# Scores of a level in one group over four banks, and attention units twelve slots apart, in a linear-attention and two-stage MLP kernel

**Profiler page.** The page is one execution under the profiler, slowest core; times in us unless marked ns, Lnnn a source line. Parts: engine busy times, 40 slices in busy tenths (PEclk is TensorE's granted clock), DMA queues, the critical chain, the costliest instruction groups (busy, mean ns, idle before and its releaser), DMA issues.

```text
span 1373.8 us, 26614 instructions
## 1 busy us (share of the span) xinstructions
PE 1346.9 (98%) x10589; PEld 1130.7 (82%) x10589; DVE 859.2 (63%) x1698; ACT 569.1 (41%) x1063; POOL 280.2 (20%) x270
## 2 busy tenths in 40 slices
PE   5899999999999999999999999999999999999999
PEld 5778788988878888878898888898887889888888
DVE  6874856985644975464787464497555478333385
ACT  1426256833233841414662323474231476111185
POOL 4767653014031002313001304000221000000000
PEclk7799999999999999999999999999999999999999
DMA  7497896866565656656655655655665465655552
GB/s 228 109 357 252 286 326 234 312 223 219 192 209 196 227 182 215 202 187 208 236 192 178 216 189 196 227 212 184 215 203 164 163 225 195 213 189 202 181 192 87
DMA packets 104682, 289.22 MB, mean 211 GB/s; under 512 B 9936, under 2 KB 64304, under 8 KB 104560
## 3 DMA queue, kind: packets, MB, share of 16 engines
q1 hardware_dynamic: 104128, 287.22, 62.3%
q10 hardware_dynamic: 432, 0.31, 0.1%
HBM read 242.61 MB, written 42.52 MB: 208 GB/s over the span
## 4 chain that ended last, share of the span: by engine, by line
PE 90%; DVE 6%; issue 2%; POOL 1%; DMA 1%; ACT 0%; DVEq 0%; SPq 0%; POOLq 0%; ACTq 0%
PE bank L742 15%; PE bank L743 13%; PE bank L744 13%; PE bank L767 9%; PE bank L768 9%; PE bank L769 9%; PE bank L793 4%; PE bank L791 4%; PE bank L792 4%; PE bank L633 3%; PE bank L691 1%; DVE RG L1265 1%; PE bank L611 1%; PE bank L663 1%; PE bank L653 1%
## 5 line engine op out<-in xcount | busy, mean ns | idle before, releaser
L967 ACT ACTIVATE HH<-GG 128x512 fp32r<-128x512 f32 x192 | 121.2, 631 | 630.5 <-PE bank L769 509.3
L742 PE MATMUL bank<-XB,RG 128*128 128x512 f32 x864 | 349.1, 404 | 3.5 <-DMA XB<-XS 3.1
L743 PE MATMUL bank<-XB,RG 128*128 128x512 f32 x864 | 340.0, 393 | 0.0
L744 PE MATMUL bank<-XB,RG 128*128 128x512 f32 x864 | 339.0, 392 | 0.0
L1215 DVE SCALAR_TENSOR_TENSOR GG<-bank,PB 128x512 f32<-128x512 f32 x192 | 133.4, 695 | 312.3 <-PE bank L744 312.0
L767 PE MATMUL bank<-HH,RG 128*128 128x512 f32 x576 | 224.3, 389 | 0.0
L768 PE MATMUL bank<-HH,RG 128*128 128x512 f32 x576 | 224.2, 389 | 0.0
L769 PE MATMUL bank<-HL,RG 128*128 128x512 f32 x576 | 224.0, 389 | 0.0
L1420 POOL TENSOR_TENSOR KU<-KU,TOT 128x256 f32<-128x256 f32 x80 | 62.2, 805 | 686.3 <-PE bank L633 686.3
L742 PEld LDWEIGHTS bank<-XB,RG 128*128 128x128 f32 x864 | 162.4, 188 | 44.4 <-issue 3.3
L744 PEld LDWEIGHTS bank<-XB,RG 128*128 128x128 f32 x864 | 162.5, 188 | 35.5
(11 more groups left out here) (121 smaller groups left out, 1687.6 us busy)
## 6 DMA issues: line engine op xcount, KB each, us to landing
RG<-scratch SPq DMA_DIRECT2D x240, 768.0 KB, 4.3
scratch<-RG SPq DMA_DIRECT2D x48, 768.0 KB, 5.3
VS<-vp SPq DMA_DIRECT2D x11, 768.0 KB, 6.1
WS<-w SPq DMA_DIRECT2D x32, 192.0 KB, 3.6
PB<-probs SPq DMA_DIRECT2D x6, 1024.0 KB, 6.9
AU<-qka SPq DMA_DIRECT2D x11, 512.0 KB, 5.4
R<-qka SPq DMA_DIRECT2D x11, 512.0 KB, 5.6
KU<-qka SPq DMA_DIRECT2D x11, 512.0 KB, 6.3
```

What stands on the lines that cost most here:

```text
L742: nc.tensor.matmul(out, w1(g, 0, kt), x_part(m, 0, kt), start=(kt == order[0]), stop=False)
L743: nc.tensor.matmul(out, w1(g, 0, kt), x_part(m, 1, kt), start=False, stop=False)
L744: last = nc.tensor.matmul(out, w1(g, 1, kt), x_part(m, 0, kt), start=False, stop=(kt == order[-1]))
L967: nc.scalar.activation(HH[:, h_slot(g)], GG[:, h_slot(g)], ACT.Copy).then_inc(high, 1)
```

**Timings so far.**

- median of three runs: 1375.36 us
- the profiled execution: its own span: 1373.8 us
- TensorE matmuls (PE), busy: 1346.9 us, 98%
- TensorE weight loads (PEld), busy: 1130.7 us, 82%
- VectorE (DVE), busy: 859.2 us, 63%
- ScalarE (ACT), busy: 569.1 us, 41%
- GpSimd (POOL), busy: 280.2 us, 20%
- share of the chain that ended last: PE 90%, DVE 6%, issue 2%
- mean granted TensorE clock: 0.987 of full speed

**Computes.**

```python
def attention(q, k, v, alpha):            # 4 batches, 8 heads, 768 tokens, head size 48
    for t in range(768):
        state = alpha[t, :, None] * state + outer(k[t], v[t])
        y[t] = q[t] @ state
    return y

x = attention(q, k, v, alpha)             # as (3072, 384)
p = probs / (probs.sum(-1) + 1e-9)        # (3072, 4)
for e in range(4):                        # w1 (4, 384, 1024), w2 (4, 1024, 384)
    x2 += p[:, e] * (relu(x @ w1[e]) @ w2[e])
h = x2 @ w_in                             # (384, 2048)
out = (h - tanh(h)) @ w_out               # (2048, 384)
```

**Change tried.** The two halves of a score level are issued as one group of products in one slot. That needs four banks instead of two: the two of `a_bank`, bank 7 (in the first MLP's slots after the fourth used by nothing else), and the one of the two `h_bank`s that the slot's own hidden values are not in. After a slot that lends a bank the next slot keeps its hidden bank. The `diagonal` also goes to the lent bank and bank 7. A unit has 15 steps instead of 17; units start at slots 5 and 17, and the second unit's `diagonal` (slot 17) follows the first unit's output products (`attend`, step 12) in the same slot. VectorE, ScalarE, GpSimd and the loads follow the new steps.

```diff
 RW = 4 * DM
-STEPS = 17
-STAGGER = 16
+FIRST_STEP = 5
+STAGGER = 12
+DIAGONAL, SCORES, TURN, DELTAS, STATES, CARRY, ATTEND, X_OUT, MOVE = 0, (2, 4, 6), 8, 9, 10, 11, 12, 13, 14
+STEPS = MOVE + 1
 
 SMALL = 0.25 ** 2
...
-    for u, first in ((2 * m + 2, 0), (2 * m + 3, STAGGER)):
+    for u, first in ((2 * m + 2, FIRST_STEP), (2 * m + 3, FIRST_STEP + STAGGER)):
         if u < UNITS and (u == AHEAD) <= s - first < STEPS:
             out.append((u, s - first))
     return out
+
+
+def slot_of(u, step):
+
+    return u // 2 - 1, FIRST_STEP + u % 2 * STAGGER + step
+
+
+def lent_to(m, s):
+
+    for u, step in units_at(m, s):
+        if step == DIAGONAL or step in SCORES:
+            return u, step
+    return None
+
+
+def turns_of_banks():
+
+    table, bank = [], 0
+    for m in range(NTB):
+        row = []
+        for s in range(SLOTS1):
+            row.append(bank)
+            if lent_to(m, s) is None:
+                bank = 1 - bank
+        table.append(row)
+    return table
+
+
+H_TURN = turns_of_banks()
+
+
+def last_in(m, s, n):
+
+    return max(x for x in range(s) if H_TURN[m][x] == n)
 
 
...
+        spare = bank[7]
 
         def sem(name):
             return ctx.enter_context(nc.semaphore(name))
@@ -357,10 +393,22 @@
             return engine.tensor_tensor(queries(u, level, 6), queries(u, level, 3),
                                         two[:, :, 1:2].to_broadcast([P, n, h]), ALU.mult)
 
+        def lent(u, step):
+            m, s = slot_of(u, step)
+            return h_bank[1 - H_TURN[m][s]]
+
         def fill_bank(u, k):
-            if u == AHEAD and k < 2:
-                return h_bank[k]
-            return bank[RING_ALONE * u + k % RING_ALONE] if u < AHEAD else a_bank[k % 2]
+            if u < AHEAD:
+                return bank[RING_ALONE * u + k % RING_ALONE]
+            if k < 2:
+                return h_bank[k] if u == AHEAD else (lent(u, DIAGONAL), spare)[k]
+            if k < 14 and (k - 2) % 4 < 2:
+                return (lent(u, SCORES[(k - 2) // 4]), spare)[k % 2]
+            return a_bank[k % 2]
+
+        def h2_bank(m, f):
+            n = 1 - H_TURN[m][SLOTS1 - 1]
+            return (h_bank[n], h_bank[1 - n], a_bank[0], a_bank[1])[f % 4]
...
 
             def attention(u, step):
                 nxt = follower(u)
-                if step == 4 and nxt is not None:
+                if step == SCORES[1] and nxt is not None:
                     sp.wait_ge(tabled[own(u)], tabs(u) + 1)
                     sp.wait_ge(keys_up[own(u)], ups(u) + 1)
                     sp.wait_ge(rotated[own(u)], ups(u) + 1)
                     load(AU[own(u)][:, :], nxt, 2, a_in[own(u)])
-                if step == 7 and nxt is not None:
+                if step == SCORES[1] + 1 and nxt is not None:
                     if u < AHEAD:
                         sp.wait_ge(filled[own(u)], filled_at(u, 3))
                     else:
                         sp.wait_ge(filled[own(u)], filled_at(u, 9))
                         sp.wait_ge(rotated[own(u)], ups(u) + 2)
                     load(R1[own(u)][:, 0:UW], nxt, 0, q_in[own(u)])
-                if step == 11 and nxt is not None:
+                if step == TURN + 1 and nxt is not None:
                     sp.wait_ge(filled[own(u)], filled_at(u, 15))
                     load(KU[own(u)][:, :], nxt, 1, k_in[own(u)])
-                if step == 15 and nxt is not None:
+                if step == ATTEND + 1 and nxt is not None:
                     sp.wait_ge(filled[own(u)], filled_at(u, 19))
                     load_values(nxt)
-                if step == 16:
+                if step == MOVE:
                     move(u)
 
...
+            def emptied(u, k):
+
+                n = turn_of(u)
+                if k < 2 or u < AHEAD and k < 14:
+                    pe.wait_ge(picked[own(u)], picks(u) + k + 1)
+                elif k < 14:
+                    pe.wait_ge(picked[own(u)], picks(u) + 2 + (k - 2) // 2 * 6 + 5 + k % 2)
+                elif k < 16:
+                    pe.wait_ge(laid[own(u)], 8 * n + 4 * (k - 13))
+                elif k < 18:
+                    pe.wait_ge(stated[own(u)], stated_at(u, states_in(u)))
+                else:
+                    pe.wait_ge(x_low[own(u)], 3 * n + (2 if k == 18 else 3))
+
+            def idle_bank(u, step):
+
+                m, s = slot_of(u, step)
+                pe.wait_ge(scaled, m * SLOTS1 + last_in(m, s, 1 - H_TURN[m][s]) + 1)
+
             def bank_free(u, k):
-                back = RING_ALONE if u < AHEAD else 2
-                if u == AHEAD and k < 2:
+                if u < AHEAD:
+                    if k >= RING_ALONE:
+                        emptied(u, k - RING_ALONE)
+                elif u == AHEAD and k < 2:
                     pe.wait_ge(stated[own(0)], stated_at(0, states_in(0)))
-                    return
-                if u == AHEAD and k < 4 or u < AHEAD and k < back:
-                    return
-                if k < 2 and u % 2 == 0:
-                    pe.wait_ge(diff_done, (u // 2 - 1) * SLOTS2 - 1 + k)
-                u0, k0 = (u, k - back) if k >= back else (u - 1, k - back + FILLS)
-                n = turn_of(u0)
-                if k0 < 2 or u0 < AHEAD and k0 < 14:
-                    pe.wait_ge(picked[own(u0)], picks(u0) + k0 + 1)
-                elif k0 < 14:
-                    pe.wait_ge(picked[own(u0)], picks(u0) + 2 + (k0 - 2) // 2 * 6 + 5 + k0 % 2)
-                elif k0 < 16:
-                    pe.wait_ge(laid[own(u0)], 8 * n + 4 * (k0 - 13))
-                elif k0 < 18:
-                    pe.wait_ge(stated[own(u0)], stated_at(u0, states_in(u0)))
+                elif k == 0:
+                    idle_bank(u, DIAGONAL)
+                elif k == 1:
+                    if u % 2 == 0:
+                        pe.wait_ge(y_out, TT * (u // 2 - 1))
+                    else:
+                        emptied(u - 1, 11)
+                elif k < 14 and k % 4 == 2:
+                    idle_bank(u, SCORES[(k - 2) // 4])
+                elif k == 3:
+                    if u == AHEAD:
+                        emptied(1, 19)
+                    else:
+                        emptied(u, 1)
+                elif k < 6:
+                    if u % 2:
+                        emptied(u - 1, k + 14)
+                    elif u == AHEAD:
+                        emptied(1, k + 13)
+                    else:
+                        pe.wait_ge(diff_done, (u // 2 - 1) * SLOTS2)
+                elif k < 14:
+                    emptied(u, k - 4)
                 else:
-                    pe.wait_ge(x_low[own(u0)], 3 * n + (2 if k0 == 18 else 3))
+                    emptied(u, k - 2)
 
             def crossed(u, c, k):
...
@@ -699,20 +776,17 @@
                     nc.tensor.matmul(out[:, 0:P], ident[:, :], ident[:, :], start=True, stop=True)
 
             def attention(u, step):
-                if step == 0:
+                if step == DIAGONAL:
                     diagonal(u)
-                if step in (1, 2):
-                    scores(u, 0, step - 1)
-                if step in (4, 5):
-                    scores(u, 1, step - 4)
-                if step in (7, 8):
-                    scores(u, 2, step - 7)
-                if step == 10:
+                if step in SCORES:
+                    scores(u, SCORES.index(step), 0)
+                    scores(u, SCORES.index(step), 1)
+                if step == TURN:
                     turn(u, 0)
                     turn(u, 1)
-                if step == 11:
+                if step == DELTAS:
                     deltas(u)
-                if step == 14:
+                if step == ATTEND:
                     attend(u, 0)
...
                         pe.wait_ge(x_low[own(u)], 3 * turn_of(u) + 3)
+                n = H_TURN[m][s]
                 if s >= 2:
-                    pe.wait_ge(scaled, m * SLOTS1 + s - 1)
+                    back = last_in(m, s, n)
+                    pe.wait_ge(scaled, m * SLOTS1 + back + 1)
+                    for x in range(back, s):
+                        if lent_to(m, x) and H_TURN[m][x] != n:
+                            u, step = lent_to(m, x)
+                            emptied(u, 0 if step == DIAGONAL else 2 + 4 * SCORES.index(step))
                 elif m:
                     pe.wait_ge(diff_done, (m - 1) * SLOTS2 + SLOTS2 - 3 + s)
                 else:
                     pe.wait_ge(picked[own(AHEAD)], picks(AHEAD) + s + 1)
-                first_product(m, g, h_bank[s % 2][:, :], x_moved=(s == 0))
+                first_product(m, g, h_bank[n][:, :], x_moved=(s == 0))
...
                 else:
-                    pe.wait_ge(scaled, (m + 1) * SLOTS1 - 1 + f)
-                first_product(m, g, h2_bank[f % 4][:, :], x_mixed=(f == 0))
+                    n = 1 - H_TURN[m][SLOTS1 - 1]
+                    pe.wait_ge(scaled, m * SLOTS1 + last_in(m, SLOTS1, n if f == 0 else 1 - n) + 1)
```

(52 more changed lines are left out.)

**Forecast.** TensorE, busy 98% of the span, was taken to bound the kernel. Removed switches (7.0 us) and a removed wait (1.6 us) summed to 8.6 us less: 1366.8 us, in a range of 1361.5 to 1373.5 us.

**After the run.** The kernel needs nearly the same time, 0.39% more.

The changed kernel takes 1380.34 us, median of four runs, against 1374.82 us for the kernel before in the same comparison: ratio 1.0039, 95% interval 1.0027 to 1.0051. It is slower, by 5.5 us, where 8.6 us less were forecast. The profiled execution spans 1379.4 us.

A forecast was written before the change was run, and what follows sets the result against it.

The forecast's parts named there:

- TensorE bounds the kernel, and a switch between large and small products costs 0.20 us, so 35 fewer give 7.0 us: On TensorE's chain: merged halves remove 30 switches, the second unit's diagonal five more, 0.20 us each, 7.0 us together.
- I count the products at their old pace: On TensorE: the products themselves were given no gain; only the 0.20 us on the next large product was counted.
- The diagonal behind the first unit's output saves another switch each: Second unit's diagonal, issued behind the first's output: five switches fewer, at 0.20 us each, within the 7.0 us.
- Unit 2's wait of 1.6 us for VectorE's picks goes: Unit 2's scores come six slots later, which should remove TensorE's 1.6 us of waiting for VectorE's picks.
- Two slots of 4.1 us hold the picks, the rotation and the scaling, 6.3 us: no stall: Between score levels: picks 2.6 us, rotation 2.35 us and scaling 1.3 us fit in two 4.1 us slots, without stall.
- The tightest place is slot 19, about a microsecond of slack: Slot 19's scores need the first unit's output banks, evicted behind the second's diagonal picks and first rotation; about 1 us slack.
- The strongest way to the other side: lent banks make TensorE wait at some 40 places, 16 us: Every level and diagonal: 0.4 us wait in 40 places, 16 us against 8.6 gained, 1383 us; chance of slower 0.07.

The follow-up runs named there:

- all four kernels that load the keys in time: The changed kernel with, in the first block, keys' load first (1372.09 us), all weights first (1394.4 us), weights first in slots 14 and 26 (1370.19 us), or first and third together (1370.37 us).

**Why the prediction was wrong.**

The main cause of the 5.5 us: in the first block of 512 tokens the queue that issues loads issued the next unit's keys 11 to 13 us later (147.1 us) than it does once the cause is removed (134.1 and 136.2 us). It stood behind weight transfers, those stood behind GpSimd, and GpSimd was preparing the next unit for 12.9 us. TensorE waited 11.5 us for the keys. With that load alone put ahead of the weight transfers of its slot, the kernel took 1372.1 us where the kernel before took 1376.2 (ratio 0.9967, interval 0.9955 to 0.9978). With one piece of weights moved ahead of the preparation in two slots, and nothing else, the kernel took 1370.2 us where the kernel before took 1376.4 (ratio 0.9953, interval 0.9936 to 0.9970), against the changed kernel's 1.0039.

- *TensorE bounds the kernel, and a switch between large and small products costs 0.20 us, so 35 fewer give 7.0 us.* The mechanism is right and the term was too small. The 0.20 us is only what the next large product shows (0.43 against 0.23 us). The group itself also got shorter: 64 products take 1.48 us, two groups of 32 take 2 x 0.82 = 1.64 us. That makes 0.36 us; with the halves of each level taken apart again a block with attention was 2.26 us longer, 0.38 us for each of six levels. I had said that I count the products at their old pace, and that was the error. The blocks after the first gained 11.0 us in all, where 28 of the switches at 0.20 us make 5.6 us. Of the 11.0 us, 0.7 are a wait for VectorE in the second block that is gone.
- *The diagonal behind the first unit's output saves another switch each.* Hardly seen alone: all that is not the joined levels is 0.3 us a block.
- *Unit 2's wait of 1.6 us for VectorE's picks goes.* The line was misread: it is two waits, 0.7 us in unit 2 (at 72 us) and 0.8 us in unit 3 (at 148 us). Both went, but in their place TensorE waited at unit 2's second level 1.3 us for GpSimd's rescaled keys and 2.4 us for VectorE's scaling, and 0.3 us in unit 3.
- *Two slots of 4.1 us hold the picks, the rotation and the scaling, 6.3 us: no stall.* True in the later blocks, where the list of TensorE's waits is empty. This is the step that failed, for the first block. I took the lengths of a block whose weights were already made, looked at banks and at VectorE alone, and did not ask what the loads and GpSimd's preparation would meet at their new steps. The keys' load had been two steps ahead of the preparation (11 and 13); the change set both to step 9. In the first block those two queues also carry the weights' loading, splitting and saving, and that ties them together.
- *The tightest place is slot 19, about a microsecond of slack.* The place was right, the slack was not there in the first block: once the wait for the keys is removed, TensorE waits 1.9 us there for VectorE's low part of the first unit's output, in all four kernels that load the keys in time.
- *The strongest way to the other side: lent banks make TensorE wait at some 40 places, 16 us.* Wrong in place and kind. The trace shows two waits of this sort, 2.4 and 0.3 us: after a slot that lends a bank the next needs the same hidden bank, and at the longer one its scaling stood behind a slow rotation. The rest were waits for the keys' load, for rescaled keys and for weights.

The balance of the first block, from its waits: TensorE's waits inside it are 11.5 + 2.7 + 2.1 + 1.3 = 17.6 us against 1.6 us before. Three stretches of products of 3.4 us each ran at half the clock, an estimated 1.7 us lost in each, against one before: 3.4 us more. With the 2.6 us that its joined groups gain as in other blocks, 16.0 + 3.4 - 2.6 = 16.8 us; measured, 16.6 us. The 2.1 us wait has the same root as the long one by the trace: in slot 30 TensorE needed weights whose low part GpSimd made only behind the preparation of unit 4 (202.5 to 215.3 us); it went with the piece made first.

What stays open: with the cause removed the kernel is 6.2 us faster than before, not the 11.0 us of the later blocks plus a first block like them. The first block still lasts 219.8 us where it lasted 215.4 before, 4.4 us more. The trace of that kernel accounts for them: waits of 1.9, 1.1, 0.9 and 0.3 us, 4.2 us against 1.6 before, and 12.0 us of products at half the clock (63.5 to 69.3 us, the block's start, and 155.3 to 161.5 us, behind the 1.9 us wait) against 3.4 before. By the same estimate that is 2.6 + 4.3 - 2.6 = 4.3 us. So more of what is left is the clock than waiting. Part of it is the block's start, which ran at half clock for 5.8 us here, for 3.4 us in the kernel before and not at all in the changed kernel's trace. That VectorE's slow rotation beside GpSimd is behind the waits was not tried by a run.

**What to carry to other kernels.**

Where steps of several engines are moved together, look at every in-order queue in the stage in which it carries the most, often the first, and list what each moved transfer or preparation will now stand behind: a queue that waits holds everything behind it, and a load that was two steps ahead of a long job may be worth 12 us by that order alone. Price a joined group from a group of that length, not only from the gap behind it; and when an order is put right, change it only in the slots where it hurts: the same edit in all slots cost 12 us more, in two slots it brought 12 us.

**What the runs showed of the hardware.**

TensorE's clock fell during the long wait. The stretches of the changed kernel from 142 to 158 us; columns: stretch, its length, busy time of PE, PEld, DVE, ACT and POOL, the granted clock, the share and rate of DMA.

```profile
142.00:146.00 4.00, 0.28 (x11) 0.13 (x6) 0.00 (x0) 0.23 (x1) 3.92 (x4) 1.00 0.08 24
146.00:150.00 4.00, 0.00 (x0) 0.00 (x0) 0.00 (x0) 0.00 (x0) 3.57 (x3) 0.61 0.80 250
150.00:154.00 4.00, 0.24 (x8) 0.25 (x12) 0.00 (x0) 0.00 (x0) 0.00 (x0) 0.50 1.05 310
154.00:158.00 4.00, 4.00 (x71) 3.45 (x68) 2.23 (x5) 0.00 (x0) 0.00 (x0) 0.61 1.04 381
```

TensorE waits from 142.3 us on. The granted clock is full in the first stretch, falls within the second (0.61) and is 0.50 in the third, the lower of its two levels (1.2 of 2.4 GHz), and the first products after the wait run at it: large products step at 0.43 us, from 157.12 us on at 0.23 to 0.26 us. The Trainium skill ("TensorE: Matmul & The Clock Gate", What's actually happening) says that the clock's default is the throttled one and that activity releases it; the trace agrees. By the products' 3.4 us at half the clock, this wait cost an estimated 1.7 us beyond its length: 11.5 became 13.2 us.

VectorE slows beside GpSimd. First the changed kernel's timeline of VectorE at 95 us and GpSimd's beside it, at work throughout; then VectorE at 163 us of the kernel with the weights before the preparation, with GpSimd idle from 162.2 to 164.9 us. The same three multiplications (L1207):

```profile
95.76 4.54 DVE L1207 TENSOR_TENSOR R<-R,TOT 128x256 f32<-128x256 f32 x3
101.28 0.68 DVE L1293 SCALAR_TENSOR_TENSOR GG<-bank,PB 128x512 f32<-128x512 f32 x1
```
```profile
94.22 2.57 POOL L1498 TENSOR_TENSOR KU<-KU,TOT 128x256 f32<-128x256 f32 x2
96.74 1.33 POOL L1498 TENSOR_TENSOR KU<-KU,AU 128x256 f32<-128x256 f32 x1
98.03 1.99 POOL L1533 TENSOR_TENSOR RG<-WS,RG 128x768 fp32r<-128x768 f32 x1
```
```profile
162.91 1.08 DVE L1207 TENSOR_TENSOR R<-R,TOT 128x256 f32<-128x256 f32 x3
```

They take 4.54 us against 1.08 us. Taken one by one, the three end at 97.07, 98.35 and 100.30 us, each 0.27 to 0.28 us after the GpSimd instruction that had begun just before it (these end at 96.79, 98.07 and 100.02 us). So here a multiplication lasted as long as the GpSimd instruction beside it. The Trainium skill ("GPSIMD Engine Reference", Specifications) says that GpSimd's way to SBUF is shared with VectorE's instructions that have two SBUF inputs; these are such, and the trace agrees: beside GpSimd they took four times as long.

The small products of 64 rows and columns show a cost for each switch to them and back to the full-size ones, 0.38 us a pair (2.26 us for six), of which 0.20 us stands on the next full-size product and 0.16 us in the length of the small group itself. The Trainium skill ("TensorEngine Tiling (Array Packing)", Key Properties) says that changing the tiling mode drains TensorE. The runs show the cost of a switch, not that a drain is its cause.
